# An mLSTM layer with two feed-forward layers: output products of narrow steps two steps behind, four places for h, ScalarE's tangent first, and a tile's finish in two parts

### What is the reference?

```python
# q, k, v, o_gate: (2, 8, 768, 40); i_gate, f_gate: (2, 8, 768)
for t in range(S):
    m_new = np.maximum(f_gate[:, :, t] + m, i_gate[:, :, t])
    f_stab = np.exp(f_gate[:, :, t] + m - m_new)
    i_stab = np.exp(i_gate[:, :, t] - m_new)
    C = f_stab * C + i_stab * einsum('bhd,bhe->bhde', vt, kt)
    n = f_stab * n + i_stab * kt
    denom = np.maximum(np.abs(n . qt), 1.0)
    y[:, :, t] = sigmoid(o_gate[:, :, t]) * (C @ qt) / denom
x = y as (1536 tokens, 320)
xn = x / sqrt(mean(x * x) + 1e-6) * rms_g
x = (silu(xn @ w_gate) * (xn @ w_val)) @ w_out      # 320 -> 1536 -> 320
h = x @ w_in                                         # 320 -> 2048
return maximum(0.01 * h, h) @ w_out2                 # 2048 -> 320
```

### What was edited?

- The output product of a 256-token step is made two steps behind its gate and value products; the two places of h_hi and h_lo, each of 512 columns, are used as four of 256 by these steps.
- ScalarE's hi_weights and ogate go from before the tangent of a step to the end of it; most tiles' normalise goes ahead of the high copy, right behind the next tangent, where the table puts T more than one step after O.
- VectorE's finish of a tile is split: the denominator before gated, the rest behind it. The update of the state moves ahead of the low part.
- The table BESIDE puts pieces of tiles 2 to 5 at later steps, and GpSimd's order follows it, with its weight parts earlier.
- The decays' scratch in DRAM is laid out by tile, so that a row of a tile's 1,024 values is contiguous for the transfers that broadcast it.

```diff
@@ -32,7 +32,7 @@
 LAST1 = [max(s for s, (t0, _, _) in enumerate(STEPS) if t0 < (c + 1) * CHUNK_TILES) for c in range(CHUNKS)]
 
 
-BESIDE = {2: (0, 1, 2, 3), 3: (3, 4, 5, 6), 4: (7, 8, 9, 10), 5: (10, 11, 12, 14), 6: (14, 15, 16, 17),
+BESIDE = {2: (0, 1, 2, 4), 3: (3, 5, 6, 8), 4: (7, 9, 10, 11), 5: (10, 12, 13, 14), 6: (14, 15, 16, 17),
           7: (17, 18, 19, 20), 8: (20, 21, 22, 23), 9: (23, 24, 25, 26), 10: (26, 27, 28, 29),
           11: (29, 30, 31, 32)}
 
...
@@ -257,6 +257,10 @@
             return {piece: [n for n, when in BESIDE.items() if when[i] == step]
                     for i, piece in enumerate("SROT")}
 
+        def at_once(n):
+
+            return BESIDE[n][3] == BESIDE[n][2] + 1
+
         def wait_lo(eng, i):
 
             if i >= DVE_W:
...
@@ -270,12 +274,34 @@
         def width(s):
             return STEPS[s][1] * P if s < STEPS1 else CHUNK
 
+        def narrow(s):
+            return s < STEPS1 and STEPS[s][1] * P < CHUNK
+
+        def slot(s):
+
+            c0 = (s // RING % 2) * (CHUNK // 2) if narrow(s) else 0
+            return s % RING, slice(c0, c0 + width(s))
+
+        def read_first(s):
+
+            return s - 2 * RING if narrow(s) else s - RING
+
+        def outs(s):
+
+            if narrow(s):
+                return (s - RING,) if s >= RING else ()
+            return (s - RING, s - 1) if narrow(s - 1) else (s - 1,)
+
         def cols2(c):
             return slice(c * CHUNK, (c + 1) * CHUNK)
 
 
         @block.sync
         def _(sp):
+
+            rows = scratch.rearrange("b h t -> (b h t)").rearrange("(n c) -> n c", n=TILES)
+            sums = scratch.rearrange("b h t -> (b h t)").rearrange("(m r t) -> r m t", r=NG, t=P)
+
             def load_att(n):
                 i = n % 2
                 if n < 2:
...
@@ -293,10 +319,8 @@
 
                 if n >= EXPO:
                     sp.wait_ge(pv_done, n - EXPO + 1)
-                b, t = n % 2, n // 2
-                src = scratch[b:b + 1, :, t * P:(t + 1) * P].broadcast_to([P, H, P])
-                sp.dma_start(expo[:, n % EXPO, :].rearrange("p (h t) -> p h t", h=H), src)\
-                    .then_inc(expo_in[n % EXPO], 16)
+                src = rows[n:n + 1, :].broadcast_to([P, H * P])
+                sp.dma_start(expo[:, n % EXPO, :], src).then_inc(expo_in[n % EXPO], 16)
 
             def load_raw(i, dst_cols, src):
                 if i >= RAW:
...
@@ -305,12 +329,13 @@
                     wait_lo(sp, i - RAW)
                 sp.dma_start(raw[:, i % RAW, 0:dst_cols], src).then_inc(raw_in[i % RAW], 16)
 
-            rows = scratch.rearrange("b h t -> (b h) t")
+
+            by_time = acum[:, :].rearrange("r (m t) -> r m t", t=P)
             sp.dma_start(gates_sb[:, :, :], gates).then_inc(gates_in, 16)
             sp.dma_start(consts_sb[:, :], consts).then_inc(consts_in, 16)
             load_att(0)
             sp.wait_ge(a_done, 1)
-            sp.dma_start(rows[:, 0:P], acum[:, 0:P]).then_inc(scratch_out, 16)
+            sp.dma_start(sums[:, 0:1, :], by_time[:, 0:1, :]).then_inc(scratch_out, 16)
             sp.wait_ge(scratch_out, 16)
             load_decays(0)
             load_decays(1)
...
@@ -318,7 +343,7 @@
             load_raw(0, W1RAW, w1[0, :, :])
             load_raw(1, W1RAW, w1[1, :, :])
             sp.wait_ge(a_done, 3)
-            sp.dma_start(rows[:, P:S], acum[:, P:S]).then_inc(scratch_out, 16)
+            sp.dma_start(sums[:, 1:, :], by_time[:, 1:, :]).then_inc(scratch_out, 16)
             load_raw(2, W1RAW, w1[2, :, :])
             sp.wait_ge(scratch_out, 32)
             load_decays(2)
...
@@ -413,27 +438,27 @@
             inverse_rms(1)
             exponents(2)
             lo_weights(2)
+            lo_weights(3)
             weigh_keys(2)
-            lo_weights(3)
+            exponents(3)
+            lo_weights(4)
             fade_state(2)
-            lo_weights(4)
-            exponents(3)
+            lo_weights(5)
             inverse_rms(2)
-            lo_weights(5)
             weigh_keys(3)
             lo_weights(6)
-            fade_state(3)
             lo_weights(7)
             exponents(4)
+            lo_weights(8)
+            fade_state(3)
+            lo_weights(9)
             inverse_rms(3)
-            lo_weights(8)
             weigh_keys(4)
-            lo_weights(9)
-            fade_state(4)
             lo_weights(10)
             exponents(5)
+            lo_weights(11)
+            fade_state(4)
             inverse_rms(4)
-            lo_weights(11)
             weigh_keys(5)
             fade_state(5)
             exponents(6)
...
@@ -525,10 +550,17 @@
                 act.wait_ge(hid_done, after(s - RING))
                 nc.scalar.activation(act_buf[:, r, :], in_ps[r][:, :], ACT.Copy).then_inc(tanh_done, 1)
 
-            def high(s, r, n):
+            def high1(s):
+                act.wait_ge(hid_done, after(s))
+                if read_first(s) >= 0:
+                    act.wait_ge(out_done, after(read_first(s)))
+                r, cols = slot(s)
+                nc.scalar.activation(h_hi[:, r, cols], hid[:, r, 0:width(s)], ACT.Copy).then_inc(hi_done, 1)
+
+            def high2(s, r):
                 act.wait_ge(hid_done, after(s))
                 act.wait_ge(out_done, after(s - RING))
-                nc.scalar.activation(h_hi[:, r, 0:n], hid[:, r, 0:n], ACT.Copy).then_inc(hi_done, 1)
+                nc.scalar.activation(h_hi[:, r, :], hid[:, r, :], ACT.Copy).then_inc(hi_done, 1)
 
             def x2_high(c):
                 act.wait_ge(out_done, after(LAST1[c]))
...
@@ -567,26 +599,24 @@
             x_high(0)
             normalise(1)
             x_high(1)
-            for i in range(2, EARLY_W):
-                hi_weights(i)
+            hi_weights(2)
+            first1(0, width(0))
+            hi_weights(3)
             for z in range(2):
                 decay(2, z)
             keep_last(2)
-
-            first1(0, width(0))
-            high(0, 0, width(0))
+            high1(0)
             for s in range(1, STEPS1 + 1):
                 work = beside(s - 1)
-                for n in work["R"]:
-                    ogate(n)
-                if EARLY_W + s - 1 < NF1:
-                    hi_weights(EARLY_W + s - 1)
                 if LAST1[-2] < s - 1 <= LAST1[-2] + GF:
                     hi_weights(NF1 + s - 2 - LAST1[-2])
                 if s < STEPS1:
                     first1(s, width(s))
                 else:
                     first2(s, s % RING)
+                for n in beside(s - 2)["O"] if s >= 2 else ():
+                    if not at_once(n):
+                        normalise(n)
                 for n in beside(s)["S"]:
                     decay(n, 1)
                     keep_last(n)
...
@@ -594,11 +624,16 @@
                     square(n)
                 for n in work["T"]:
                     x_high(n)
-                high(s, s % RING, width(s))
+                high1(s) if s < STEPS1 else high2(s, s % RING)
                 for n in work["O"]:
-                    normalise(n)
+                    if at_once(n):
+                        normalise(n)
                 for n in beside(s + 1)["S"]:
                     decay(n, 0)
+                for n in work["R"]:
+                    ogate(n)
+                if EARLY_W + s - 1 < NF1:
+                    hi_weights(EARLY_W + s - 1)
                 if s - 1 in LAST1:
                     x2_high(LAST1.index(s - 1))
 
...
@@ -608,15 +643,15 @@
                     if c == 0:
                         hi_weights(NF1 + GF + f)
                     first2(s, s % RING)
-                    high(s, s % RING, CHUNK)
+                    high2(s, s % RING)
                 y_copy(c)
 
             first2(STEPS1 + CHUNKS * GF + 1, 1)
-            high(STEPS1 + CHUNKS * GF + 1, 1, CHUNK)
+            high2(STEPS1 + CHUNKS * GF + 1, 1)
             with act.Fori(STEPS1 + CHUNKS * GF + RING, STEPS1 + GROUPS * CHUNKS * GF, RING) as s:
                 for r in range(RING):
                     first2(s + r, r)
-                    high(s + r, r, CHUNK)
+                    high2(s + r, r)
 
 
         @block.vector
...
@@ -718,7 +753,7 @@
                 dve.wait_ge(dc_done, n + 1)
                 nc.vector.tensor_tensor(st, st, c_ps[0:HEAD_ROWS, 0:PAIRS * DV], ALU.add).then_inc(state_done, 1)
 
-            def finish(n):
+            def denominator(n):
 
 
                 dve.wait_ge(pv_done, n + 1)
...
@@ -731,6 +766,10 @@
                 then(nc.vector.scalar_tensor_tensor(out=den[:, 0:H].unsqueeze(2), in0=nq, scalar=1.0, in1=other,
                                                     op0=ALU.max, op1=ALU.max))
                 nc.vector.reciprocal(den[:, H:2 * H], den[:, 0:H])
+
+            def finish(n):
+
+                both = within_ps(n)[:, 0:H * DV].rearrange("p (h d) -> p h d", h=H)
                 dve.wait_ge(ogate_done, n + 1)
                 then(nc.vector.scalar_tensor_tensor(
```

(40 more changed lines are left out.)

### What did one profiled run look like?

The page is one execution under the profiler, slowest core; times in us unless marked ns, Lnnn a source line. Parts: engine busy times, 40 slices in busy tenths (PEclk is TensorE's granted clock), DMA queues, the critical chain, the costliest instruction groups (busy, mean ns, idle before and its releaser), DMA issues.

```text
span 455.1 us, 8152 instructions
## 1 busy us (share of the span) xinstructions
PE 429.4 (94%) x3202; PEld 377.0 (83%) x3202; DVE 237.7 (52%) x439; ACT 195.6 (43%) x431; POOL 90.8 (20%) x92
## 2 busy tenths in 40 slices
PE   2769889999999999999999999999999999999997
PEld 1658878999978888888888888899999999999996
DVE  7556676667656565654743335534334334443534
ACT  1774663565526353423533224554343343333332
POOL 1455656412211111100333201441000000000000
PEclk9999989999999999999999999999999999999999
DMA  5876356331321250000122200310000000010101
GB/s 154 296 234 191 121 180 202 121 120 61 92 91 37 83 169 3 0 1 0 65 63 65 63 1 1 99 61 0 1 0 1 0 2 0 1 58 1 58 1 58
DMA packets 21444, 31.37 MB, mean 69 GB/s; under 512 B 1328, under 2 KB 15296, under 8 KB 21408
## 3 DMA queue, kind: packets, MB, share of 16 engines
q1 hardware_dynamic: 21408, 30.87, 21.4%
HBM read 28.85 MB, written 2.02 MB: 68 GB/s over the span
## 4 chain that ended last, share of the span: by engine, by line
PE 79%; issue 6%; POOL 5%; DMA 4%; DVE 2%; ACT 2%; SPq 1%; POOLq 0%; DVEq 0%; ACTq 0%
PE gate_ps L968 22%; PE value_ps L968 21%; PE out_ps L1040 9%; PE out_ps L1004 9%; PE turn_ps L1040 6%; POOL w_sb L397 3%; PE out_ps L1008 3%; PE c_ps L1040 3%; PE turn_ps L943 2%; DMA att_sb<-in_tok 1%; PE turn_ps L904 1%; DMA att_sb<-in_qk 1%; PE turn_ps L921 1%; POOL w_sb L399 1%; DMA decay_scratch<-acum 1%
## 5 line engine op out<-in xcount | busy, mean ns | idle before, releaser
L531 ACT ACTIVATE h_hi<-hid 128x512 fp32r<-128x512 f32 (+1 forms) x94 | 55.1, 586 | 115.0 <-DVE hid L767 76.3
L780 DVE TENSOR_TENSOR h_lo<-hid,h_hi 128x512 fp32r<-128x512 f32 (+1 forms) x94 | 69.8, 743 | 57.2 <-ACT h_hi L531 56.9
L968 PE MATMUL gate_ps<-x_hi,w_sb 128*128 128x512 f32 (+1 forms) x280 | 69.5, 371 | 4.5 <-DVE act_buf L761 3.5
L968 PE MATMUL value_ps<-x_hi,w_sb 128*128 128x512 f32 (+1 forms) x280 | 69.6, 371 | 0.0
L968 PEld LDWEIGHTS gate_ps<-x_hi,w_sb 128*128 128x128 f32 x280 | 47.7, 192 | 13.6 <-issue 4.4
L968 PEld LDWEIGHTS value_ps<-x_hi,w_sb 128*128 128x128 f32 x280 | 47.7, 193 | 6.2
L761 DVE SCALAR_TENSOR_TENSOR act_buf<-act_buf,gate_ps 128x512 f32<-128x512 f32 (+1 forms) x46 | 26.1, 568 | 47.4 <-ACT act_buf L519 47.4
L1004 PE MATMUL out_ps<-h_hi,w_sb 128*128 128x512 f32 (+1 forms) x184 | 47.6, 345 | 1.1 <-DVE h_lo L780 1.1
L519 ACT ACTIVATE act_buf<-gate_ps 128x512 f32<-128x512 f32 (+1 forms) x46 | 23.0, 499 | 47.3 <-PE gate_ps L968 47.2
L405 POOL TENSOR_TENSOR w_sb<-raw,w_sb 128x704 fp32r<-128x704 f32 x16 | 27.5, 1720 | 78.1 <-ACT w_sb L513 78.1
L1040 PE MATMUL out_ps<-w_sb,h_hi 128*128 128x320 f32 x192 | 42.9, 308 | 0.0
(11 more groups left out here) (138 smaller groups left out, 724.1 us busy)
## 6 DMA issues: line engine op xcount, KB each, us to landing
raw<-in_w SPq DMA_DIRECT2D x12, 544.0 KB, 5.3
expo<-decay_scratch SPq DMA_DIRECT2D x12, 512.0 KB, 5.5
att_sb<-in_tok SPq DMA_DIRECT2D x12, 484.0 KB, 5.4
raw<-in_w SPq DMA_DIRECT2D x16, 352.0 KB, 2.8
att_sb<-in_qk SPq DMA_DIRECT2D x24, 160.0 KB
out_y<-y_acc SPq DMA_DIRECT2D x12, 160.0 KB, 1.9
consts_sb<-in_consts SPq DMA_DIRECT2D x1, 129.5 KB, 3.0
gates_sb<-in_gates SPq DMA_DIRECT2D x1, 96.0 KB, 2.4
```

What stands on the lines that cost most here:

```text
L531: nc.scalar.activation(h_hi[:, r, 0:n], hid[:, r, 0:n], ACT.Copy).then_inc(hi_done, 1)
L780: nc.vector.tensor_tensor(h_lo[:, r, 0:n], hid[:, r, 0:n], h_hi[:, r, 0:n].bitcast(F32), ALU.subtract).then_inc(h_done, 1)
L968: last = nc.tensor.matmul(ps[:, 0:n], lhs, rhs, start=(j == 0), stop=(j == len(xs) - 1))
```

### What were the times without the change?

| what | before |
|---|---|
| median of 3 runs | 456.73 us (455.63 to 456.83) |
| time of the profiled execution, its span | 456.91 us, 455.1 us |
| PE busy (matmul) | 429.4 us (94%) |
| PEld busy (weight load) | 377.0 us (83%) |
| DVE, ACT, POOL busy | 237.7, 195.6, 90.8 us |
| DMA | 21444 packets, 31.37 MB |

### What was predicted before the run?

Behind about 110 us the prediction took TensorE as the bound, so gains lay before that, where TensorE waits. It summed 456.7 - 4.0 - 0.5 - 0.9 = 451.3 us, with a range of 447.5 to 455.6 us.

### Did it help?

New time over old: 0.9932, so faster.

The changed kernel took 453.59 us (median of 7 runs, 451.39 to 454.35) against 455.86 us for the kernel before (7 runs). The ratio, taken over all runs, is 0.9932 with an interval of 0.9917 to 0.9948: about 3.1 us faster, clear of noise. One of the 71 runs of experiments 1 to 12, of the kernel in experiment 7, was in a slow state (536.47 us at a granted clock of 0.76) and is left out.

The account below looks back on a forecast made before the run.

Parts of the forecast that it names:

- The largest term: TensorE's waits from 28 to 110 us, 7.4 us in all: 4.0 us go, the rest returns as new waits.
- the waits for xn: TensorE's waits for xn between 28 and 110 us: later transpositions take most of their 1.8 us.
- the wait "gate_ps for act_buf": TensorE's wait for VectorE's gated product, 28 to 110 us: most of 3.5 us goes with tangent first and finish split.
- The 1.1 us for h_lo: TensorE's wait for h_lo, 28 to 110 us: 1.1 us goes, as the output product follows a whole step later.
- The 0.5 us for the clock: From 60 to 68 us, clock granted at 0.79: fewer gaps may bring some back, counted as 0.5 us.
- The 0.9 us for the start: Wait for tile 1's keys at the start: contiguous rows make the decays' transfer 2.7 us, not 3.6 us, gaining 0.9 us.
- The way to slower that I gave: First ten steps: late weight copies hold up GpSimd's low parts, costing 8 us, so 459.3 us; slower by over 0.3%: 0.09.

Follow-up runs that it names:

- experiments 1 to 12: Twelve follow-up kernels, edits of the kernel before, of the changed kernel or of one another, each run beside the kernel before; 449.56 to 464.25 us.
- experiment 7: Changed kernel with output products one step behind, the old table for tiles 2 to 5 and GpSimd's old order: 454.96 us, ratio 0.995.

### Why the forecast of a gain was right, and which of its reasons were not

The forecast was 451.3 us, 5.4 us faster; measured were 453.59 us and, by the ratio of all runs (0.9932), 3.1 us. The main cause of the gain is the new table of steps for tiles 2 to 5 with GpSimd's new order: put alone into the kernel before, they took it from 456.14 to 451.68 us (ratio 0.9905), 4.3 us. The layout of the scratch alone brought 1.1 us (0.9976). The output products two steps behind, alone, cost 2.3 us (1.005). The three sum to -4.3 - 1.1 + 2.3 = -3.1 us, the measured change; each of them is uncertain by some 0.6 us, so the agreement is closer than it has to be.

- **The largest term was 4.0 us out of 7.4 us of TensorE's waits. That its size is near the 4.3 us is in part luck, and most of it had the wrong owner.** I gave most of it to ScalarE's tangent coming first and VectorE's split finish. From the kernel with its output products back at one step (450.39 us, 0.9875), ScalarE's weights put back ahead of the tangent left 450.00 us and VectorE's order put back 450.96 us: neither can be measured. The same kernel with the old table and GpSimd's old order took 454.96 us (0.995), 3.4 us more by the ratio. Beside the old table the two orders seem to bring about 1.2 us together (0.9976 with the layout alone, 0.995 with the orders added), but the intervals overlap a little. And the waits themselves shrank by less than 4.0 us: with the table and GpSimd's order alone they went from 9.9 to 7.1 us between 20 and 110 us, and the clock from 60 to 68 us, 1.00 in place of 0.79, is part of the 4.3 us too. In the changed kernel the waits for xn, of whose 1.8 us most was to go, were still 1.4 us.
- **I had read the wait "gate_ps for act_buf" one engine deep, and it began two engines further back.** In the kernel before, ScalarE's weight copies waited 5.7 us from 28 to 84 us for raw weights, whose buffers GpSimd had not freed; with the table and GpSimd's order alone, 0.9 us, and GpSimd ended the last large low part of the first layer's weights at 72.7 us, not 86.0 us. A copy that has its data takes 1.1 us. The longest of the waits, in the kernel before, shows it: GpSimd ended a low part at 58.68 us, the transfer of the next raw block was issued at 58.76 us, the copy waited 2.14 us for it, the tangent stood right behind the copy, then came the gated product, and TensorE sat idle for 1.78 us.

```profile
58.36 0.32 POOL L399 TENSOR_TENSOR w_sb<-raw,w_sb 128x64 fp32r<-128x64 f32 x1
58.76 8.00 SPq L306 DMA_DIRECT2D raw<-in_w  x2
61.09 1.11 ACT L513 ACTIVATE w_sb<-raw 128x1088 fp32r<-128x1088 f32 x1 [2.14 <-DMA raw<-in_w]
62.10 0.36 ACT L519 ACTIVATE act_buf<-gate_ps 128x256 f32<-128x256 f32 x1
62.50 0.42 DVE L761 SCALAR_TENSOR_TENSOR act_buf<-act_buf,gate_ps 128x256 f32<-128x256 f32 x1 [0.28 <-ACT act_buf L519]
63.06 1.19 PE L968 MATMUL gate_ps<-x_hi,w_sb 128*128 128x256 f32 x4 [1.78 <-DVE act_buf L761]
```

- **That chain is one way by which the old table costs, and not the only one.** With the tangent first and the old table (454.96 us) ScalarE waits nowhere for raw weights, and the time is lost all the same, with 3.0 us of waits for xn, 2.5 us for h_lo and a clock of 0.72 from 68 to 76 us. That the table and the order together are the cause is shown; how the gain divides between the ways, and between the table and the order, is not. The new table with GpSimd's old order took 464.25 us, with a wait of 5.1 us for one block of weights; the new order with the old table was not run.
- **The 1.1 us for h_lo is the term with the wrong sign.** Two steps behind did remove the wait. But in step 1 TensorE has to wait for the gated product of that step. On VectorE that product stands behind the low part of h (0.8 us) and the scores of tile 2 (1.3 us), and the low part waits for ScalarE's copy of h, which stands behind eight exponentials (2.4 us). Before, the first output product filled part of that time. Moved to the next step, it leaves 2.0 us idle (2.1 us where it alone was changed). Where it alone was changed, TensorE's waits from 28 to 110 us are 7.6 us in place of 7.4 us: the idle time only moved, and the loss is that of the clock, below. Nor was the change needed for h_lo: with the new orders and one step behind there is no wait for it.
- **The 0.5 us for the clock had, in sum, the wrong sign too.** The stretch at 0.79 from 60 to 68 us went, as forecast; that was worth about 1.7 us, an estimate from the 0.21 that was missing over 8 us. But another came: after the wait of 2.0 us the granted clock was 0.50 from 38 to 42 us, the lower level of 1.2 GHz, and the third and fourth gate products were 8.0 us apart in place of 5.1 us: 2.9 us. That the wait is the cause is shown: with a product made twice inside it, 1.0 us of useless work, the kernel took 451.39 us, 1.8 us less than the changed kernel by its ratio (0.9892), with the clock at 1.00. With step 1 reordered and two steps behind kept it took 451.14 us. The Trainium skill says in "TensorE: Matmul & The Clock Gate", section "What's actually happening", that a gate sets the clock by how busy TensorE has been; the trace agrees, the clock fell after idle time (to 0.50 after the wait of 2.0 us) and kept at 1.00 where that was filled.
- **The 0.9 us for the start was right** (1.1 us measured alone), and for its reason: the broadcasts of the decays took 4.8 us from issue to landing in place of 5.6 us, and TensorE's wait for the keys was 1.1 to 1.7 us in nine of ten profiles with the new layout, 2.3 to 3.0 us in all four with the old one. In the changed kernel it can't be seen: with the old layout it took 452.05 us (0.992, interval 0.9894 to 0.9947). The profiled run of that waited 1.5 us in step 1 and kept its clock. That an earlier start lengthens the wait and loses the clock fits this, but it was not shown. The seven runs of the changed kernel fall into two groups, five from 453.02 to 454.35 us and two at 451.39 and 451.50 us; one of the slower group was profiled, so whether the other two kept their clock isn't known.
- **The way to slower that I gave,** low parts of weights late because of ScalarE's new order, did not come: in the changed kernel TensorE waits for no weights. It came only where GpSimd's order was put back.

One part of the change is smaller than the section on it says: T is more than one step behind O for tiles 2 and 3 alone, so only those two normalise operations go ahead of the high copy.

Eight of the twelve kernels tried beside it have a lower median than the changed kernel. The fastest are three: one step behind (450.39 us), that with ScalarE's weights first (450.00 us), and that with seven filling products ahead of step 0 (449.56 us). They can't be told apart by these runs, and the next ones, VectorE's order back (450.96 us) and step 1 reordered (451.14 us), hardly from them.

### What carries over to other kernels?

Follow a small wait of the busiest engine back until an engine has work in its queue that it could do but for the instruction in front. Here GpSimd sat 4.6 us before a one-column power with weights behind it. The new order did not shorten that wait (4.7 us with the table and the order alone); it put one more block of weights ahead of it, and this with the new table was worth more than all moves nearer to TensorE. Work that is pushed later leaves a hole; look at what waits there, and count the clock behind the hole, which here cost more (2.9 us) than the hole itself (2.0 us). A change that is two good parts and one bad one shows as a modest gain, and only running its parts alone tells that the kernel could have had 6 us.

### What did the hardware show that I had not expected?

- **The clock row and the matmuls can disagree.** In the kernel before the clock row says 1.00 from 28 to 32 us, while its matmuls of 256 columns started 213 ns apart, and 120 ns apart later: a little over half speed. In the changed kernel the row says 0.50 from 28 to 30 us, at the same rate. In the kernel with filling products the same matmuls of step 0 ran at the full rate at once, for most of them. And in the profiled run with only the table and GpSimd's order changed the matmuls stayed some 213 ns apart until about 37.7 us, under a row of 1.00; that run took 453.94 us, where the median of its kernel is 451.68 us. So the rate of equal matmuls is to be read beside the clock row.
- **A subtraction on VectorE can take over five times as long beside GpSimd's.** The low part of h of 256 columns took 0.42 to 0.43 us alone and 2.31 us beside GpSimd's subtraction of 2.36 us. VectorE, then GpSimd, kernel before:

```profile
63.86 2.31 DVE L780 TENSOR_TENSOR h_lo<-hid,h_hi 128x256 fp32r<-128x256 f32 x1 [0.48 <-ACT h_hi L531]
```
```profile
63.52 2.36 POOL L397 TENSOR_TENSOR w_sb<-raw,w_sb 128x1024 fp32r<-128x1024 f32 x1
```

  Its mean from 26 to 84 us is 1156 ns in the kernel before and 767 ns in the changed one. The Trainium skill, "GPSIMD Engine Reference", section "1. Specifications", says that GpSimd's SBUF interfaces are shared with VectorE, with contention for VectorE's instructions with two SBUF inputs; the trace agrees, since both inputs of this one are in SBUF, and the gated product, which reads one input from PSUM, kept to 0.42 us throughout.
